# Router logits between two expert layers: from TensorE products to multiply-and-sums on VectorE

**Profile.** How to read it: one execution, slowest core, us unless ns; L and a number is a source line. 1 busy time by engine, 2 the same in 40 slices (tenths; PEclk the granted TensorE clock), 3 DMA queues, 4 the chain that set the end, 5 groups by cost and what they waited for, 6 DMA issues and landing times.

```text
span 433.5 us, 10573 instructions
## 1 busy us (share of the span) xinstructions
PE 379.6 (88%) x3300; PEld 358.4 (83%) x3301; DVE 158.0 (36%) x329; ACT 141.9 (33%) x255; POOL 173.9 (40%) x304
## 2 busy tenths in 40 slices
PE   1798899927999999999999999805999999999991
PEld 1597799817999999999999999604999999999990
DVE  4375566685443211111110114038321445415410
ACT  1365455400455222222221125200422454425410
POOL 5884999623302322222222221215242444324511
PEclk9999999976999999999999999956899999999996
DMA  7799963103996011111111150101945999484010
GB/s 129 136 311 313 206 150 95 54 18 96 391 393 242 21 37 37 37 37 37 37 37 37 37 182 0 42 11 39 352 161 172 342 320 334 165 309 182 27 37 15
DMA packets 66507, 60.40 MB, mean 139 GB/s; under 512 B 43894, under 2 KB 59429, under 8 KB 66481
## 3 DMA queue, kind: packets, MB, share of 16 engines
q1 hardware_dynamic: 60656, 47.28, 34.9%
q0 software_dynamic: 3712, 10.22, 7.4%
q10 hardware_dynamic: 2112, 2.57, 1.8%
HBM read 51.27 MB, written 10.09 MB: 142 GB/s over the span
## 4 chain that ended last, share of the span: by engine, by line
PE 70%; POOL 9%; issue 7%; DVE 6%; DMA 4%; ACT 1%; POOLq 0%; SPq 0%; DVEq 0%; ACTq 0%
PE p_h L1135 34%; PE p_o L1164 27%; POOL sc L525 4%; PE p_sm L1116 2%; PE p_xt L1104 2%; POOL prod L512 2%; DMA xg<-x_rows,src_idx 2%; DMA x_rows<-y_row,dst_now 1%; POOL r_sc L507 1%; PE p_yt L1110 1%; DMA w_col<-in_w 1%; DMA lg<-x_rows 1%; DVE row_oh L345 1%; DVE k_sc L765 1%; PE p_sm L1120 1%
## 5 line engine op out<-in xcount | busy, mean ns | idle before, releaser
L1135 PE MATMUL p_h<-xT,w_sb 128*128 128x128 f32 x1296 | 152.5, 279 | 1.4 <-ACT xT L622 1.4
L1135 PEld LDWEIGHTS p_h<-xT,w_sb 128*128 128x128 f32 x1296 | 151.6, 195 | 1.9 <-issue 1.9
L948 DVE SCALAR_TENSOR_TENSOR h_lo<-p_h,h_hi 128x512 fp32r<-128x512 f32 x54 | 37.4, 692 | 162.4 <-ACT h_hi L707 162.4
L1164 PE MATMUL p_o<-w_hi,h_hi 128*128 x216 | 76.8, 356 | 0.0
L1164 PE MATMUL p_o<-w_lo,h_hi 128*128 x216 | 74.6, 345 | 0.0
L1164 PE MATMUL p_o<-w_hi,h_lo 128*128 x216 | 73.0, 338 | 0.0
L707 ACT ACTIVATE h_hi<-p_h 128x512 fp32r<-128x512 f32 x54 | 32.3, 598 | 114.5 <-PE p_h L1135 114.5
L537 POOL TENSOR_TENSOR dst_mark<-zeros 128x1 f32<-128x1 f32 x54 | 13.6, 252 | 137.8 <-DVE y_row L960 102.5
L797 DVE TENSOR_TENSOR w_lo<-w_raw,w_hi 128x1024 fp32r<-128x1024 f32 x36 | 42.1, 1221 | 14.6 <-ACT w_hi L622 14.5
L1164 PEld LDWEIGHTS p_o<-w_hi,h_hi 128*128 128x128 f32 x216 | 40.6, 188 | 3.1 <-issue 3.1
L1164 PEld LDWEIGHTS p_o<-w_lo,h_hi 128*128 128x128 f32 x216 | 40.7, 188 | 0.3
(11 more groups left out here) (170 smaller groups left out, 423.1 us busy)
## 6 DMA issues: line engine op xcount, KB each, us to landing
w_raw<-in_moe_w SPq DMA_DIRECT2D x12, 1536.0 KB, 8.7
w_sb<-in_moe_w SPq DMA_DIRECT2D x12, 1536.0 KB, 9.3
k_raw<-in_k SPq DMA_DIRECT2D x12, 192.0 KB, 3.5
r_raw<-in_r SPq DMA_DIRECT2D x12, 192.0 KB, 3.9
v_raw<-in_v SPq DMA_DIRECT2D x12, 192.0 KB, 3.8
x_rows<-x_rows SPq DMA_DIRECT2D x12, 192.0 KB, 2.2
out<-zeros ACTq DMA_DIRECT2D x1, 2304.0 KB, 9.2
xg<-x_rows,src_now POOLq DMA_INDIRECT x27, 3.7
```

Of the source, the lines that this page charges most:

```text
L948: stt(h_lo[:, at, :], p_h[n][:, :, :], 0.0, h_hi[:, at, :].bitcast(F32), ALU.max, ALU.subtract).then_inc(h_ready[layer], 1)
L1135: last = mm(p_h[half][:, f, :], w1_sb[place][:, c, col:col + P], xT[:, c, :], start=(c == 0), stop=(c == DC - 1))
L1164: last = mm(p_o[:, 0:DM], lhs[:, f, :], rhs[:, here], start=(f == 0 and m == 0), stop=(f == FC - 1 and m == 2))
```

**Old kernel.**

| what | value |
|---|---|
| median of 3 executions | 434.01 us (432.62 to 434.83) |
| the profiled execution, its own time | 435.53 us |
| its span in the profile | 433.5 us |
| TensorE busy | 379.6 us (88%) |
| VectorE busy | 158.0 us (36%) |
| ScalarE busy | 141.9 us (33%) |
| GpSimd busy | 173.9 us (40%) |
| chain that ended last, TensorE's part | 70% |
| chain, line 1135 (`p_h`) and line 1164 (`p_o`) | 34% and 27% |

**Computes.**

```python
# layer 1: x is the attention's output, (1536, 384)
logits = x @ moe_w_gate + modality_bias[modality_id]
e_idx = argmax(logits); gate = softmax(logits)[e_idx]
x = gate * (relu(x @ w1[e_idx]) @ w2[e_idx])
# layer 2: the same on x, without the bias, each expert taking at most 384 rows
logits = x @ moe2_w_gate                      # (1536, 8): the logits that the change touches
e_idx = argmax(logits); gate = softmax(logits)[e_idx]
out = gate * (relu(x @ w1[e_idx]) @ w2[e_idx])   # 0 for rows beyond the capacity
```

**Modification.** The logits of the first layer's tiles, but for the last tile, are made by VectorE. The router's weights (384 x 8) are sent to all 128 partitions by one DMA of 12 KB a partition, issued after the attention's rows are written, and ScalarE lays them out expert by expert ahead of its first tile. For each tile VectorE runs eight `tensor_tensor_reduce` instructions, each of which multiplies the 384 values of `y_row` with one expert's weights and sums them into one column. Four stand ahead of the first `h_lo` instruction of the next tile and four between its two. The last tile keeps its turn and products on TensorE. TensorE's turns, products and the two copies of the router leave the loop.

```diff
+        wg2_nat = sb("wg2_nat", [P, DM, E])
+        wg2_all = sb("wg2_all", [P, E, DM])
+        lg_prod = sb("lg_prod", [P, E // 2, DM])
...
+            for b in range(B):
+                sp.wait_ge(x1_written[b], 16 * (NU // B))
+            sp.dma_start(wg2_nat[:, :, :], wg2.partition_broadcast(P)).then_inc(wg2_spread, 16)
             sp.wait_ge(plan_known, 1)
...
-                if layer == 0 and not first:
-                    router_yT(j - 1)
                 turn_x(layer, j + 1)
-                if layer == 0 and not first:
-                    router_lg(j - 1)
...
             exponentials(0)
+            act.wait_ge(wg2_spread, 16)
+            copy(wg2_all[:, :, :], wg2_nat[:, :, :].rearrange("p d e -> p e d")).then_inc(wg2_turned, 1)
             last = all_tiles(act, 0, tile, lambda: turn_x(0, 0))
...
                 for n in range(2):
+                    if routes:
+                        row_logits(j - 1, 1 - par, n)
                     dve.wait_ge(h_high[layer], 2 * j + n + 1)
...
-                if layer == 0 and not (isinstance(j, int) and j == 0):
-                    finish_row(j - 1, 1 - par)
+
+            def row_logits(j, par, half):
+
+                if half == 0:
+                    dve.wait_ge(wg2_turned, 1)
+                    dve.wait_ge(y_scaled[0], j + 1)
+                    wait_pos(dve, row_ready, j)
+                else:
+                    dve.wait_ge(lg_half, j + 1)
+                for n in range(E // 2):
+                    e = half * (E // 2) + n
+                    last = nv.tensor_tensor_reduce(out=lg_prod[:, n, :], in0=y_row[par][:, 0:DM], in1=wg2_all[:, e, :],
+                                                   op0=ALU.mult, op1=ALU.add, scale=1.0, scalar=0.0,
+                                                   accum_out=y_row[par][:, DM + e:DM + e + 1])
+                last.then_inc(row_ready if half else lg_half, 1)
...
-                if routes:
-                    router_turn_y(j - 1, 1 - par)
                 turn_x(layer, j + 1, 1 - par)
...
-                    if f == 2 and routes:
-                        wait_pos(pe, row_ready, j - 1)
-                        router_logits(j - 1)
-                    if f == FH + 1 and routes:
-                        pe.wait_ge(lg2T_ready, j)
...
-                        if f == FH + 1 and m == 0 and routes:
-                            router_turn_lg()
```

More of the change, by code:

```diff
@@ L233, in chain_program @@
         yTr = sb("yTr", [P, DC, T])
-        lg2T = sb("lg2T", [E, T])
+        wg2_nat = sb("wg2_nat", [P, DM, E])
+        wg2_all = sb("wg2_all", [P, E, DM])
+        lg_prod = sb("lg_prod", [P, E // 2, DM])
         with ExitStack() as pa:
@@ L252, in chain_program @@
         p_sl = pb("p_sl", [P, 512])
-        lgT_ps, lgr_ps = p_sm[0:E, 0:T], p_sm[:, 256:256 + E]
+        lgr_ps = p_sm[:, 256:256 + E]
         rank_ps = p_rk[:, 0:NT * E].rearrange("p (c e) -> p c e", e=E)
@@ L322, in chain_program @@
         yTr_ready = sem("yTr_ready")
-        lg2_made = sem("lg2_made")
-        lg2T_ready = sem("lg2T_ready")
         lg2_turned = sem("lg2_turned")
+        lg_half = sem("lg_half")
         row_ready = sem("row_ready")
@@ L328, in chain_program @@
         layer_marked = sem("layer_marked")
+        wg2_spread = sem("wg2_spread")
+        wg2_turned = sem("wg2_turned")
         N_SMALL, N_ROUTER = 3, 4
@@ L694, in router_yT @@
             def router_yT(j):
-                act.wait_ge(y_turned, j + 1)
+                act.wait_ge(y_turned, 1)
                 copy(yTr[:, :, :], p_yt[:, 0:DM].rearrange("p (c t) -> p c t", t=T)).then_inc(yTr_ready, 1)
-            def router_lg(j):
-                act.wait_ge(lg2_made, j + 1)
-                copy(lg2T[:, :], lgT_ps).then_inc(lg2T_ready, 1)
             def tile(layer, j, par, what):
@@ L943, in tile @@
             def tile(layer, j, par, what):
+                routes = layer == 0 and not (isinstance(j, int) and j == 0)
                 for n in range(2):
+                    if routes:
+                        row_logits(j - 1, 1 - par, n)
                     dve.wait_ge(h_high[layer], 2 * j + n + 1)
@@ L953, in tile @@
                     by_place(dve, what, split_low)
-                if layer == 0 and not (isinstance(j, int) and j == 0):
-                    finish_row(j - 1, 1 - par)
+            def row_logits(j, par, half):
[11 more added lines that the diff above has]
+                last.then_inc(row_ready if half else lg_half, 1)
             def finish_row(j, par):
-                dve.wait_ge(lg2_turned, j + 1)
+                dve.wait_ge(lg2_turned, 1)
                 nv.tensor_copy(y_row[par][:, DM:XW], lgr_ps).then_inc(row_ready, 1)
@@ L1111, in router_turn_y @@
                 last.then_inc(y_turned, 1)
[L1113 to L1120, removed]
             def tile(layer, j, par, what):
                 g = pe.snap(what >> 1, min_val=0, max_val=2 * E)
-                routes = layer == 0 and not (isinstance(j, int) and j == 0)
                 def hidden(place):
@@ L1176, in _ @@
                     router_turn_y(last, par)
-            with pe.If(last > 0):
-                pe.wait_ge(row_ready, last)
-            pe.wait_ge(yTr_ready, last + 1)
+            pe.wait_ge(yTr_ready, 1)
             for c in range(DC):
```

**Estimate beforehand.** The prediction took TensorE to bound the kernel where the change acts: 434.0 us less 23.0 us (1.64 us in each of 14 first-layer tiles) is 411.0 us, taken as 411.5 us, range 408.5 to 418.

**Effect.** Faster: a run takes 5.2% less time than it did.

The changed kernel takes 410.34 us (median of 4, 409.86 to 410.56) where the kernel before took 433.31 us (median of 4, 430.54 to 434.83). The ratio is 0.948, with a 95% interval of 0.945 to 0.952: 22.97 us less.

What follows compares the result with a forecast made beforehand.

Steps and rivals of the forecast that it cites:

- its own sum: Whole kernel: 434.0 us less 23.0 us of first-layer TensorE time gives 411.0 us; 411.5 us was taken.
- The price: First-layer tiles: TensorE's saving is 11.55 - 9.91 = 1.64 us in each of 14 tiles, 23.0 us.
- The price of VectorE's work: VectorE in first-layer tiles: a multiply-and-sum of 384 takes about 0.55 us, four take 2.2 us.
- The forecast push of 0.2 us: VectorE, first-layer tiles: the second four multiply-and-sums outlast their 1.99 us gap, delaying the second `h_lo` by about 0.2 us.
- about 1 us of slack: Before TensorE's 13th of 24 products: the second `h_lo` can come about 1 us later without delaying TensorE.
- The way to a slower kernel: VectorE's chain: multiply-and-sums of about 1 us exceed TensorE's allowance by 2.6 us, ending near 448 us; slower given 0.06.
- tight: Three tiles splitting a new expert: VectorE has 9.4 us of work in a tile of 9.9 us.
- fit under the first routing: Before the first layer's tiles: the weights' broadcast and ScalarE's layout should be hidden by the first routing; no size given.

**Why the prediction was right.**

**The main cause.** The forecast was 411.5 us, and the changed kernel took 410.34 us. Turning the rows, multiplying them with the second router's weights and turning the logits back held TensorE for 1.64 us in each of 14 tiles, and TensorE alone sets the pace of a tile. With that work gone, the distance between two tiles of the first layer fell from 11.55 to 9.90 us, and 14 x 1.64 = 23.0 us is the whole gain of 22.97 us (433.31 to 410.34 us). That the two agree to 0.03 us is luck: against 13 more executions of the kernel before (median 432.08 us) the gain is 21.7 us. The 0.5 us by which the forecast exceeds its own sum (434.0 less 23.0 us) had no reason given. When the same turns and products were put back on TensorE as filler on constant data, without any wait, and VectorE kept making the logits, the kernel took 431.44 us and its tiles were 11.54 us apart. So the gain was TensorE's time and not the handshakes, the two copies on ScalarE or the earlier scatter.

**The price was taken from the right place.** The prediction did not add up the router's matmuls; it compared a first-layer tile with a second-layer tile, which is the same work without the router (11.55 less 9.91 us). That difference holds the idle gaps beside the router's small products, which busy times do not show. The filler experiment shows their make-up. The three turns put back alone lengthened a tile by 0.33 us. The weight loads of the output products usually start 0.175 us apart. Around the six narrow matmuls two steps of them took 1.30 us (192.96 to 194.26) in place of 0.35 us, and around the turn of the logits 0.70 us (195.67 to 196.37): 0.95 and 0.35 us, together 1.3 us. The idle times of about 0.25 us before them, which the trace of before marks as "issue", were there with every wait of the router's work removed.

**The price of VectorE's work was right, and its slack was there but smaller.** The prediction put a multiply-and-sum of 384 at about 0.55 us, from 1.03 ns an element between two other instructions. It measured 552 ns, with a start every 0.48 us. The Trainium skill, page "VectorE: DVE Perf Modes", section "The TRN2 errata — SBUF-src ops pay a fixed extra latency per instruction", gives (N+151)/0.96 ns for a float32 `tensor_tensor`, an estimate of 557 ns for 384; this trace agrees, for a fused multiply-and-sum too. The forecast push of 0.2 us on the second `h_lo` did not come, because four instructions took 4 x 0.48 = 1.9 us and not 2.2 us. Behind that push about 1 us of slack was claimed: the second `h_lo` was ready at 204.46 and wanted 2.1 us after 203.51, the start of the first output product, which is 1.15 us without the push. (Half of 9.91 less 5.52 us is 2.2 and not 2.1; 2.19 was measured.) About 0.8 us is there. In one tile of the changed kernel the second `h_lo` ends at 191.05 and the 13th product starts at 191.97, and where that product does wait for it, it starts 0.14 us after its end:

```profile
190.36 0.69 DVE L951 SCALAR_TENSOR_TENSOR h_lo<-p_h,h_hi 128x512 fp32r<-128x512 f32 x1
191.80 0.34 PE L1164 MATMUL p_o<-w_hi,h_lo 128*128 x1
191.97 0.34 PE L1164 MATMUL p_o<-w_hi,h_hi 128*128 x1
```

The prediction counted from the first output product of the kernel before, which stood behind the three turns. With these gone it comes 0.33 us sooner: the second `h_lo` starts 0.59 us after it (200.27 and 199.68) where it started 0.26 us after it before (203.77 and 203.51). 1.15 less 0.33 us is the 0.8 us that was found.

Adding one such instruction there cost nothing that can be told (410.86 us), and adding four (1.92 us) cost 1.15 us a tile and 13.7 us in all (424.00 us). VectorE's 53.8 us of added busy time is free only up to that edge.

**The way to a slower kernel did not occur.** The way that the prediction named needed a multiply-and-sum of about 1 us; the measured interval is half of that. The three tiles in which VectorE also splits a new expert's weights were called tight, at 9.4 us of work in 9.9 us. They held, at 9.85, 10.08 and 9.91 us between scalings: the work is 8 x 0.48 + 1.4 + 3.5 = 8.7 us.

**One term was not priced.** The broadcast and the new layout of the weights were said to "fit under the first routing", without a number. They do, with little to spare. From ScalarE's exponentials to its copy of the first turned tile it is 13.42 us (87.64 to 101.06) in the changed kernel and 13.26 us (90.76 to 104.02) in the one before, 0.16 us more. ScalarE's timeline of the changed kernel:

```profile
93.80 5.78 ACT L628 ACTIVATE wg_all<-wg_nat 128x3072 f32<-128x3072 f32 x1 [5.88 <-DMA wg_nat<-in_moe_w_gate]
101.06 0.49 ACT L628 ACTIVATE xT<-p_xt 128x384 f32<-128x384 f32 x1 [1.49 <-PE p_xt L1120]
```

The DMA took 6.3 us to land and the copy 5.78 us, and ScalarE was then idle for 1.49 us before the first turned tile came. Had the two taken over 1.5 us more, the first tile would have waited, since the copy stands ahead of it on ScalarE.

**What to carry to other kernels.**

Where one engine never waits, price what is taken off it by the distance between two like pieces of work with and without it, not by busy time: a few thin matmuls in the middle of a stream of large ones cost their gaps as well. Then find, for the engine that takes the work on, which of its results the bound engine needs next and when, and put the added work in pieces ahead of each; here two groups of four, of 1.9 us each, fit into gaps of 2.6 and 2.0 us, with 0.8 us to spare behind the second, and four more there already cost 1.15 us a tile. Any work that is moved to the start of a stage should be priced against the first thing behind it on its engine.

**What the runs showed that was not expected.**

A product with only 8 weight columns held TensorE about as long as one with 128. These are groups of instructions of the kernel before, from 205 to 270 us: operation, shapes and count, then busy us, mean ns and idle before.

```profile
L1135 PE MATMUL p_h<-xT,w_sb 128*128 128x128 f32 x269 | 31.0, 275 | 0.0
...
L1116 PE MATMUL p_sm<-yTr,wg_sb 128*8 128x128 f32 x36 | 4.9, 273 | 0.0
```

The starts say the same: the six narrow products of a tile take 0.82 us and the 48 wide ones 5.52 us, and with 0.27 us for the last of each that is a start every 0.11 us in both.

ScalarE's copy that reads every eighth float32 took 5.78 us for 3072 elements, 1.88 ns each; its copies of 1024 neighbouring elements take 1.055 us, 1.03 ns each. The Trainium skill, page "Advanced Engine Details and Errata", section "SBUF Cachelines", says that SBUF is read in lines of 16 bytes and that a new line at every access costs performance; here every access is 32 bytes from the last, and the trace agrees with that rule. No run here changes the stride alone.

The execution that is profiled can be 2 to 3 us off for reasons that lie outside the change. The first turned tile of the first layer was copied at 104.02 us in the kernel before, at 101.06 us in the changed one, and at 103.61 us in the one with filler, whose code up to there is that of the changed one. And the first tile after each routing depends on when TensorE's clock rises. The windows below, of the changed kernel and of the one with filler, both start with the second layer's first products: busy time of each engine, then the granted clock, the DMA share and GB/s.

```profile
277.30:279.30 2.00, 2.00 (x12) 2.00 (x13) 0.34 (x3) 0.00 (x0) 1.43 (x4) 0.67 0.42 61
279.30:281.30 2.00, 2.00 (x12) 2.00 (x11) 0.00 (x0) 0.00 (x0) 0.00 (x0) 0.50 0.98 340
281.30:283.30 2.00, 2.00 (x19) 2.00 (x19) 0.69 (x1) 0.60 (x1) 0.00 (x0) 0.98 1.07 394
```

```profile
302.60:304.60 2.00, 2.00 (x18) 2.00 (x19) 0.26 (x2) 0.00 (x0) 1.36 (x4) 1.00 0.45 59
304.60:306.60 2.00, 2.00 (x21) 2.00 (x20) 0.41 (x1) 0.60 (x1) 0.00 (x0) 1.00 1.01 362
```

In the changed kernel the clock was granted at 0.50 (1.2 GHz) for some of the first tile and its 48 products took 7.25 us; with filler it was at 1.00 (2.4 GHz) from the start and they took 5.62 us. That is 1.6 us of difference that does not come from the programs: the kernel before took 7.25 us there too, and the one with four more multiply-and-sums, whose TensorE program is that of the changed kernel, took 5.62 us. In the changed kernel and in the one with filler, TensorE had been mostly idle at 0.50 during the routing before (about 1 us busy in 4 us). What decides when it rises was not tried; only the distances between tiles, where the windows from 120 to 250 us show 1.00, are free of it.
